# Adding the residual x on VectorE from a GpSimd sum, instead of by identity matmuls into PSUM

## The diff under test

The identity matmuls and their fp32r identity go. GpSimd adds xT_hi and xT_lo into `xT_sum`, one tile at a time, between its other work; the new tensor lies in the memory of xT_lo. VectorE takes each finished tile out of PSUM and adds `xT_sum` in the same instruction, at new places in its program; ScalarE's copies go. In the last batch VectorE's `slab_l` stand between the adds, and SyncE's late slab loads wait for the last add.

```diff
 # GpSimd
+            def x_sum(b, m):
+                pool.wait_ge(u_done.sem, u_done.done(b, 3))
+                nc.gpsimd.tensor_tensor(xT_sum[:, m, 0:S], xT_hi[:, m, 0:S].bitcast(F32), xT_lo[:, m, 0:S].bitcast(F32),
+                                        ALU.add).then_inc(xs_ready.sem, 1)
...
-                for m in range(3):
-                    g_l(b, m)
+                g_l(b, 0)
+                g_l(b, 1)
+                x_sum(b, 0)
+                g_l(b, 2)
+                x_sum(b, 1)
                 if not last:
                     v_lo_(n, 2)
+                x_sum(b, 2)
+                if not last:
                     v_lo_(n, 3)
+                x_sum(b, 3)
+                if not last:
                     q_sub(n, 2)
                     q_sub(n, 3)
                     k_lo_(n, 2)
 # TensorE, y_t
-                for part in (xT_hi, xT_lo):
-                    for h in range(2):
-                        mm(feat_bank(slot, h)[:, 0:HALF], identr[:, :], part[:, m, h * HALF:(h + 1) * HALF],
-                           start=(part is xT_hi), stop=False)
...
-                                 False, kk == KT - 1)
+                                 kk == 0, kk == KT - 1)
 # ScalarE
-            def y_t_out(b, m, first):
-                act.wait_ge(yt_done.sem, yt_done.done(b, m))
-                if not first:
-                    act.wait_ge(st_u[m], b * 32)
-                copy(halves(us[:, m]), feat(YT_SLOT[m])).then_inc(yt_ready.sem, 1)
 # VectorE
+            def y_t_out(b, m, first):
+                dve.wait_ge(yt_done.sem, yt_done.done(b, m))
+                dve.wait_ge(xs_ready.sem, xs_ready.done(b, m))
+                if not first:
+                    dve.wait_ge(st_u[m], b * 32)
+                ve.tensor_tensor(halves(us[:, m]), feat(YT_SLOT[m]), halves(xT_sum[:, m, 0:S]), ALU.add
+                                 ).then_inc(yt_ready.sem, 1)
...
                 g_l3(b)
                 if first:
                     small_weights()
+                    dve.wait_ge(s_lo["v"], 1)
                 if not last:
                     qT_l(n, 0)
+                y_t_out(b, 0, first)
+                if not last:
                     k_colmax(n, 1)
+                else:
+                    slab_l(1)
+                y_t_out(b, 1, first)
+                if not last:
                     qT_l(n, 1)
                     k_sub(n, 2)
                     k_sub(n, 3)
+                else:
+                    slab_l(2)
+                y_t_out(b, 2, first)
+                if not last:
                     q_max(n, 2)
                     q_max(n, 3)
+                else:
+                    slab_l(3)
+                y_t_out(b, 3, first)
+                if not last:
                     q_sum(n, 2)
                     q_sum(n, 3)
                     kv_inv(n, 2)
-                else:
-                    slab_l(1)
-                    slab_l(2)
-                    slab_l(3)
                 y_l(b, 0)
 # SyncE, last batch
-            sp.wait_ge(yt_done.sem, yt_done.done(B - 1, 3))
+            sp.wait_ge(yt_ready.sem, yt_ready.done(B - 1, 3))
```

More of the change, by code:

```diff
@@ L123, in fused_block @@
         ident, _ = place("ident", [P, P])
-        identr, _ = place("identr", [P, P], F32R)
         minus_half, _ = place("minus_half", [P, 1])
@@ L171, in fused_block @@
         xT_hi, _ = place("xT_hi", [P, KT, SXD], F32R)
-        xT_lo, _ = place("xT_lo", [P, KT, SXD], F32R)
+        xT_lo, o = place("xT_lo", [P, KT, SXD], F32R)
+        xT_sum, _ = place("xT_sum", [P, KT, SXD], F32, o)
         g_hi, g_at = place("g_hi", [P, KT, S], F32R)
@@ L295, in fused_block @@
         s_const = sem("s_const")
-        s_identr = sem("s_identr")
         s_zero = sem("s_zero")
@@ L336, in fused_block @@
         xl_ready = event("xl_ready", 4)
+        xs_ready = event("xs_ready", 4)
         v_done = event("v_done", 5)
@@ L824, in batch @@
                 if first:
-                    pe.wait_ge(s_identr, 1)
                     pe.wait_ge(s_lo["wout"], KT)
@@ L1032, in _ @@
             act.wait_ge(s_const, 4)
-            copy(identr[:, :], ident[:, :]).then_inc(s_identr, 1)
             def wsg_h(js):
@@ L1158, in batch @@
                     act.wait_ge(s_lo["v"], 1)
-                y_t_out(b, 0, first)
                 if last:
                     slab_h(2)
-                y_t_out(b, 1, first)
                 if not last:
@@ L1168, in batch @@
                     slab_h(3)
-                y_t_out(b, 2, first)
                 if not last:
@@ L1176, in batch @@
                     slab_h(4)
-                y_t_out(b, 3, first)
                 y_h(b, 0)
```

## What the kernel has to compute

```python
# attention: B=8, H=8, S=576, head_dim=64
q_s = softmax(q, axis=-1);  k_s = softmax(k, axis=2)      # over head_dim; over tokens
kv = np.einsum('bhsd,bhse->bhde', k_s, v)
x = np.einsum('bhsd,bhde->bhse', q_s, kv)                  # then (B, S, 512)
# first MLP
h = gelu_tanh(x @ w_in)                                    # 512 -> 1024
u, v = h[..., :512], h[..., 512:]
v_n = (v - mean) / sqrt(var + 1e-6) * g_ln
v_s = np.einsum('ts,bsd->btd', w_sg, v_n) + b_sg[None, :, None]
x = x + (u * v_s) @ w_out                                  # the sum that the change moves
# second block
u = x + (x.T @ U @ V).T                                    # rank 32, over tokens
out = u + np.maximum(u @ w_ch1, 0) @ w_ch2                 # 512 -> 2048 -> 512
```

## Where the time went without the edit

| what | before |
|---|---|
| median of 3 runs | 1491.47 us |
| the profiled execution: its own time / its span | 1492.85 / 1490.8 us |
| TensorE busy (matmul), share of the span | 1441.6 us, 97% |
| VectorE / ScalarE / GpSimd busy | 649.2 / 506.8 / 396.4 us |
| one middle batch, 318.6 to 393.2 us: TensorE / VectorE / ScalarE / GpSimd busy | 72.66 / 55.72 / 41.77 / 38.36 us |
| granted TensorE clock in that batch | 1.00 |
| TensorE waited for k_lo of GpSimd, 60 to 690 us | 2.7 us in 6 waits, longest 1.8 |
| TensorE waited for kv_lo of VectorE, 60 to 690 us | 7.8 us in 13 waits, longest 1.1 |
| GpSimd, 343 to 378 us: idle before q_full (L1273), waiting for VectorE's qmax | 7.3 us |
| GpSimd, same stretch: idle before v_lo (L1258), waiting for ScalarE's v_hi | 3.5 us |
| VectorE, 128x576 out of PSUM with one SBUF operand (L1526, `gate`), mean | 787 ns |

### Profiler output for the unedited kernel

One profiled execution on the slowest core, in us unless ns is written; L12 is line 12 of the kernel. 1 busy time (PEld: TensorE's weight loads), 2 busy tenths in 40 slices (PEclk: granted clock), 3 DMA queues, 4 the chain that ended last, 5 costly groups with the idle time before them and its releaser, 6 DMA issues.

```text
span 1490.8 us, 20084 instructions
## 1 busy us (share of the span) xinstructions
PE 1441.6 (97%) x7865; PEld 1262.3 (85%) x7865; DVE 649.2 (44%) x1081; ACT 506.8 (34%) x886; POOL 396.4 (27%) x312
## 2 busy tenths in 40 slices
PE   5899999999999999999999999999999999999997
PEld 5698989999998989897888888888888888888886
DVE  6576868686877777664321111112111121111111
ACT  5555555555545555543211111111111111111111
POOL 6474636364463636423001001010000101001010
PEclk9899999999999999999999999999999999999999
DMA  9313131313122232064000000000000000000001
GB/s 235 67 44 86 36 81 49 80 41 79 58 63 74 53 84 53 32 184 131 0 29 29 28 1 29 29 29 29 13 16 28 28 28 28 28 0 28 0 28 29
DMA packets 134313, 74.05 MB, mean 50 GB/s; under 512 B 103104, under 2 KB 119616, under 8 KB 133248
## 3 DMA queue, kind: packets, MB, share of 16 engines
q1 hardware_dynamic: 130240, 72.49, 17.1%
q10 hardware_dynamic: 4032, 0.98, 0.3%
HBM read 54.57 MB, written 18.87 MB: 49 GB/s over the span
## 4 chain that ended last, share of the span: by engine, by line
PE 73%; DVE 13%; ACT 5%; POOL 5%; issue 3%; ACTq 1%; DVEq 0%; POOLq 0%
PE psum L801 9%; PE psum L803 9%; PE psum L891 9%; PE psum L802 9%; PE psum L893 9%; PE psum L892 9%; PE psum L635 8%; POOL us L1300 2%; POOL q_full L1273 1%; DVE vn_full L1507 1%; DVE tmp_u L1514 1%; PE psum L574 1%; DVE k_full L1416 1%; PE psum L623 1%; PE psum L625 1%
## 5 line engine op out<-in xcount | busy, mean ns | idle before, releaser
L1614 DVE SCALAR_TENSOR_TENSOR hid_lo<-psum,hid_hi 128x512 fp32r<-128x512 f32 x144 | 99.6, 692 | 617.8 <-ACT hid_hi L1109 617.8
L1109 ACT ACTIVATE hid_hi<-psum 128x512 fp32r<-128x512 f32 x144 | 86.1, 598 | 577.2 <-PE psum L803 577.2
L1392 POOL TENSOR_TENSOR oT<-ub_lo,ub_hi 128x512 f32<-128x512 f32 x36 | 46.2, 1317 | 703.4 <-PE psum L906 701.0
L801 PE MATMUL psum<-ub_hi,slab_hi 128*128 128x512 f32 x576 | 227.3, 395 | 0.0
L891 PE MATMUL psum<-hid_hi,slab_hi 128*128 128x512 f32 x576 | 224.2, 389 | 1.1 <-ACT tmp_u L942 1.1
L803 PE MATMUL psum<-ub_hi,slab_lo 128*128 128x512 f32 x576 | 224.5, 390 | 0.0
L893 PE MATMUL psum<-hid_hi,slab_lo 128*128 128x512 f32 x576 | 224.2, 389 | 0.0
L802 PE MATMUL psum<-ub_lo,slab_hi 128*128 128x512 f32 x576 | 224.2, 389 | 0.0
L892 PE MATMUL psum<-hid_lo,slab_hi 128*128 128x512 f32 x576 | 224.1, 389 | 0.0
L891 PEld LDWEIGHTS psum<-hid_hi,slab_hi 128*128 128x128 f32 x576 | 108.1, 188 | 23.8 <-issue 1.3
L803 PEld LDWEIGHTS psum<-ub_hi,slab_lo 128*128 128x128 f32 x576 | 108.1, 188 | 23.0
(11 more groups left out here) (149 smaller groups left out, 2789.6 us busy)
## 6 DMA issues: line engine op xcount, KB each, us to landing
ub_full<-u_scratch SPq DMA_DIRECT2D x9, 1024.0 KB, 5.5
v_full<-in_v SPq DMA_DIRECT2D x32, 256.0 KB, 2.9
u_scratch<-us SPq DMA_DIRECT2D x32, 256.0 KB, 2.1
slab_full<-in_moe_w_ch SPq DMA_DIRECT2D x32, 256.0 KB, 5.4
out_dram<-obuf SPq DMA_DIRECT2D x8, 1024.0 KB, 3.9
k_full<-in_k SPq DMA_DIRECT2D x62, 128.0 KB, 2.7
q_full<-in_q SPq DMA_DIRECT2D x60, 128.0 KB, 2.7
v_full<-in_v SPq DMA_DIRECT2D x64, 32.0 KB, 2.4
```

Of the source, the lines that this page charges most:

```text
L801: mm(o, slab_hi[m][:, 0, wc], ub_hi[s][:, kk], start=(kk == 0), stop=False)
L1109: nc.scalar.activation(hid_hi[:, m % 2], psum[:, 4 + m % 2, :], ACT.Relu).then_inc(hh_ready.sem, 1)
L1614: ve.scalar_tensor_tensor(out=hid_lo[:, m % 2], in0=psum[:, 4 + m % 2, :], scalar=0.0, in1=hid_hi[:, m % 2].bitcast(F32), op0=ALU.max, op1 ...
```

## Forecast, written ahead of the run

TensorE was taken to bound the kernel, with k_lo's chain absorbing most of the matmuls' 17 us. Seven batches lose +4 to +10 us, the last gives back about 2 us: 1496.5 us, range 1488 to 1503.

## Measured

Change in run time: +1.5%.

The kernel after takes 1514.95 us (median of 4 runs, 1511.26 to 1516.62) against 1492.19 us before (median of 4 runs, the earlier three among them); the ratio is 1.0151, 95% interval 1.013 to 1.0171. The profiled execution took 1511.26 us, with a span of 1509.5 us.

What follows compares the result with a forecast made beforehand.

Steps and rivals of the forecast that it cites:

- The matmuls' 17 us: Sixteen identity matmuls out of every batch on TensorE, 2.1 us a batch; little expected to survive in the seven overlapping batches.
- the chain take 5.8 us: Third tile's end to k_lo: add about 0.79, q_max 0.8, GpSimd 4.0, gaps 0.2 us; TensorE then stands about 2.5 us.
- The contention with GpSimd: Fourth gate's product and g_lo on VectorE now run beside GpSimd, which may delay the first tile by up to 1 us.
- The range of +0.6 to +1.5 us for a middle batch: Claimed loss in each of the seven batches that overlap the next one, +4 to +10 us in all.
- the forecast's 356.4 us: Claimed time near which the third tile ends on TensorE after the change, putting k_lo at 362.2 us.
- the 0.6 that the forecast gave without the contention: k_lo on GpSimd was to come at 362.2 us, about 0.6 us later than before.
- The last batch was to give back about 2 us: The last batch has no next one to overlap, so it was to gain about 2 us.

## Afterwards

### Why the prediction was right in its direction and wrong in its size

The forecast was slower, by 5 us over the 1491.47 us then known (1496.5 us, range 1488 to 1503); the change made it slower by 22.8 us (1514.95 against 1492.19 us).

**The main cause.** In the middle batches TensorE isn't bound by its own work alone. A chain that leaves it after the third tile, through VectorE (q_max) and GpSimd (two subtractions, k_lo), ends as late as TensorE does. With the identity matmuls taken out and nothing put in their place (the result then lacks x) the kernel took 1489.1 us, only 3.5 us less than the kernel before. The work that the change puts in their place is waited for: at full clock the adds on VectorE cost a middle batch about 1.0 us and the sums on GpSimd about 1.2 us, against the 0.5 us that the matmuls give. And behind TensorE's longer stands its granted clock fell, which cost about 9 us more by the medians. With GpSimd's sums put back the kernel took 1501.8 us (+12.7), and with VectorE's adds as well 1514.95 us (+13.1). Put in the other order, the adds alone gave 1508.8 us (+19.7), and the sums then +6.2. The two do not add up in a fixed way, as both act through TensorE's waits, and a wait can also bring the clock down.

**The matmuls' 17 us would mostly not survive: right.** The forecast had the chain take 5.8 us from the third tile's end against 3.2 us of work on the fourth tile, so that TensorE would stand about 2.5 us. The chain took 5.6 us, and TensorE stood 2.4 us in each of the six middle batches and 1.8 us in the first: 16.4 us in all against 2.7 before.

**The contention with GpSimd: right as a mechanism.** The fourth gate's product took 1.91 instead of 0.76 us, TensorE waited 1.0 us for g_hi and 0.4 us for g_lo, and with the sums gone the product was back at 0.76 us. The forecast allowed up to 1 us for this; with the copies on ScalarE, the sums cost about 1.2 us a batch at full clock (79.6 to 79.9 us against 78.5 to 78.7).

**The range of +0.6 to +1.5 us for a middle batch: too low.** At full clock a batch grew by 1.7 us, from 79.1 to 80.8. The net is the 0.5 us that the matmuls give, about 1.2 us for the sums and 1.0 us for the adds. At full clock the loss lies ahead of k_lo. Take one middle batch of the kernel after, from its copy of t1s on ScalarE at 388.59 us to the next at 470.45, and the batch of the kernel before that begins at 296.56. The first tile's fourth product started 1.1 us later than before (441.67 us, 53.1 us into the batch, against 348.54 us, 52.0 us into its batch). The third tile ended 61.2 us into the batch, where the forecast's 356.4 us is 59.8. So k_lo ended 66.8 us into the batch against 65.0: 1.8 us later than before, and not the 0.6 that the forecast gave without the contention.

**The granted clock was left out altogether: the largest miss.** The sum went by durations at full clock, so this term stood at nothing. But behind the 2.4 us stand the granted clock was 0.68 and 0.90 in the next two windows of 4 us, and batches of 80.8 us became 81.8 to 83.5 in four of the six middle batches. In the batch from 388.59 to 470.45 us it cost 0.9 us behind k_lo: 15.07 us from there to the next copy, against 14.15 before; a batch of the kernel after that kept its clock took 14.14. With 20 useless matmuls put into the stand of each batch the kernel after fell from 1514.95 to 1505.9 us. The kernel with VectorE's adds but without GpSimd's sums fell from 1508.8 to 1495.6 us, and its middle batch from 81.9 us at a mean clock of 0.96 to 79.8 at 1.00. So the clock cost about 9 us of the 22.8 by the medians. In the profiled execution, the fastest of the four, the four batches lost 5.9 us to it, and the kernel before lost 1.2 us in one batch. The Trainium skill (TensorE: Matmul & The Clock Gate, "HAM oscillation — how this bites in real kernels") tells of a kernel whose waits let TensorE's clock drop, so that each next piece of work starts slow. The trace agrees in kind: busy 1.57 of 4 us, then 0.68 of the full clock.

**The first batch was counted like the others.** It lost 4.0 us (its copy of t1s starts at 142.57 instead of 138.55 us). In it GpSimd also splits w_out (5.0 us before, 5.5 after), and its third g_lo now comes behind a sum and ends at 109.3 us instead of 107.0: TensorE waited 2.7 us for g_lo. With ScalarE's copies in place of the adds, the sums cost 3.9 us up to that point (140.92 against 137.00 us).

**The last batch was to give back about 2 us: wrong.** It gave 0.15 us (64.78 against 64.93). Without the sums it took 63.4 us, with the tiles taken out by ScalarE's copies and by VectorE's adds alike, so the sums ate 1.4 us. In the kernel after TensorE waits in this batch 0.4 us for GpSimd's g_lo, 0.4 us for VectorE's g_lo and 0.3 us for g_hi. The kernel with the sums but ScalarE's copies has the same three waits; the kernel before and the one with neither sums nor adds show none of them.

Added up over the profiled spans: first batch +4.0; the six middle ones 1.8, 4.4, 2.7, 2.7, 2.7 and 0.5 us (14.8; the kernel before had one with a mean clock of 0.98 itself, 80.3 us, hence the 0.5); last −0.15. That is 18.7 of 18.7 us. The median of the four runs lies 4 us above the profiled one, and the clock of the other three was 0.982 to 0.986 against its 0.987.

The profiled executions of the kernel with the sums but ScalarE's copies and of the kernel after are 10.5 us apart in span. Of these, the time up to the first batch's copy has 1.7 us and the last none; in the six middle ones about 6.2 us are the adds at full clock, and the 2.6 us left are the lower clock (estimates: 79.75 and 80.8 us for a batch at full clock). What stays open is why the clock falls further in one batch than in another: for the same 2.4 us stand its mean was 0.96 in one middle batch, 0.98 in three and 1.00 in two.

### What to carry to other kernels

An engine that is 97% busy isn't always the one that a chain goes through: take each new piece of work, and ask what in that engine's queue stands behind it and who waits for that, on past the first wait that you find. With the two q_max put ahead of the third add, the stand for k_lo fell by 1.2 us and the batch by only 0.4. When the bound engine will newly stand still, price the clock as well as the stand; here the new waits at full clock cost 1.7 us a batch and the lower clock behind them up to 2.7 more. Sums put into another engine's idle time aren't free if they slow an operation that the bound engine waits for: one product on VectorE took 1.91 us beside GpSimd instead of 0.76.

### What was not expected of the hardware

A stand of TensorE as short as 2.4 us, in a batch with shorter ones of 1.0, 0.4 and 1.1 us, was followed by stretches at the lower clock in four of six middle batches. Shorter ones can be too: in one middle batch of the kernel before a stand of 1.0 us for kv_lo was followed by a clock of 0.58 over 4 us (578 to 582 us), while the other five kept 1.00. With the stand for k_lo at 1.2 us and no identity matmuls, sums or adds, five of six middle batches kept a mean clock of 1.00, and one fell to 0.98, at that same wait for kv_lo and not behind k_lo. A stretch at the lower clock does not always cost time: with the stand for k_lo filled, the batches with and without one took 80.7 to 81.0 us. Useless matmuls in the stand made the kernel faster twice, by 9.1 and by 13.2 us, with 140 more matmuls in each execution.
